# SyncE's queue order in the expert phase: raw W2, then the rows' move, then raw W1

## The edit

SyncE issues its transfers in program order on one queue. Before, an expert's turn on SyncE was: raw W2 of the next expert, move of the rows of the first block, moves of the further blocks, raw W1 of three experts ahead. After, raw W1 of three experts ahead stands right behind the move of the first block, and the moves of the further blocks follow it. For expert 0 there is no W1 at its end any more: W1 of expert 3 now follows the first move of expert 1, and W1 of expert 4 follows expert 1's last move, as before. SyncE's loop over the experts is unrolled; the other engines keep theirs.

```diff
-            def raw_w1_next(e, s):
+            def raw_w1_next(e):
 
-                sp.wait_ge(w1_lo_dve, 4 * e + 7)
-                raw(0, e + 3, raw_w1[s], raw_w1_in[s])
+                sp.wait_ge(w1_lo_dve, 4 * e - 5)
+                raw(0, e, raw_w1[e % 2], raw_w1_in[e % 2])
...
-            def expert(e, s, ahead):
+            def expert(e):
 
                 first, end = block_range(sp, e)
-                if not (isinstance(e, int) and e == 0):
-                    if ahead > 0:
+                if e > 0:
+                    if e + 1 < E:
                         raw_w2_next(e + 1)
                     step(first)
+                    if e == 1:
+                        raw_w1_next(3)
+                    elif e + 3 < E:
+                        raw_w1_next(e + 3)
                 rest(sp, first, end, step)
-                if ahead > 2:
-                    raw_w1_next(e, 1 - s)
+                if e == 1:
+                    raw_w1_next(4)
 
             sp.wait_ge(tables, 1)
-            expert(0, 0, 3)
-            with sp.Fori(1, E - 4, 2) as ee:
-                expert(ee, 1, 3)
-                expert(ee + 1, 0, 3)
-            expert(E - 3, 1, 2)
-            expert(E - 2, 0, 1)
-            expert(E - 1, 1, 0)
+            for e in range(E):
+                expert(e)
```

## What the kernel has to compute

```python
for b in range(B):
    prev_e = -1
    for s in range(S):
        fresh_e = int(np.argmax(logits[b, s]))
        if s == 0 or local_gate[b, s] < 0.5:
            e = fresh_e
        else:
            e = prev_e if prev_e >= 0 else fresh_e
        prev_e = e
        ls = logits[b, s] - logits[b, s].max()
        p = np.exp(ls)
        p /= p.sum() + 1e-09
        h = np.maximum(x[b, s] @ w1[e], 0.0)
        out[b, s] = p[e] * (h @ w2[e])
```

## Where the time went without the edit

| what | value |
|---|---|
| time, median of 3 runs | 422.95 us (419.13 to 422.97) |
| time of the profiled execution | 423.83 us |
| its span | 421.6 us |
| TensorE matmul busy | 403.9 us, 96% |
| ScalarE busy | 210.9 us, 50% |
| VectorE busy | 238.3 us, 57% |
| granted TensorE clock, mean | 0.989 of full speed |
| granted clock in the slice from 242.4 to 253.0 us | 0.6 (tenths of full speed) |
| starts of two matmuls in a row at 241 us, at 248 us | 0.23 us, 0.43 us apart |
| raw transfers of 1 MB in all | 32, of 8.5 us (28) and 7.8 us (4) from issue to landing |
| largest rate in a slice of the span | 414 GB/s |
| relus (`hs`) of the first half, block by block, from 229 us | 229.29, 245.27, 259.69, 271.50, 283.32, 295.13, 308.50, 322.26, 334.06, 345.88, 357.72, 369.54, 381.38, 393.22, 405.08 |
| experts' first blocks among these | 229.29 (1), 295.13 (2), 308.50 (3), 345.88 (4), 369.54 (5), 393.22 (6), 405.08 (7) |

### Its profile

One profiled execution on the slowest core, in us unless ns is written; L12 is line 12 of the kernel. 1 busy time (PEld: TensorE's weight loads), 2 busy tenths in 40 slices (PEclk: granted clock), 3 DMA queues, 4 the chain that ended last, 5 costly groups with the idle time before them and its releaser, 6 DMA issues.

```text
span 421.6 us, 7386 instructions
## 1 busy us (share of the span) xinstructions
PE 403.9 (96%) x2637; PEld 335.9 (80%) x2638; DVE 238.3 (57%) x310; ACT 210.9 (50%) x293; POOL 95.7 (23%) x103
## 2 busy tenths in 40 slices
PE   7999999999999999999999969999988999999992
PEld 3888799887889987878788758888766887888882
DVE  4788739982004978686387232117783265656760
ACT  2334678670115765561557142226764275656750
POOL 3344872000000000027421022221121212203230
PEclk9999999999999999999999969999999999999998
DMA  8999900000520009555347942324886367593730
GB/s 292 405 413 414 378 2 2 0 2 0 200 100 0 2 0 382 217 201 163 119 159 248 405 155 75 100 98 171 336 287 233 128 250 281 161 397 116 260 99 27
DMA packets 29162, 76.68 MB, mean 182 GB/s; under 512 B 5007, under 2 KB 14991, under 8 KB 24784
## 3 DMA queue, kind: packets, MB, share of 16 engines
q1 hardware_dynamic: 25936, 67.79, 42.3%
q0 software_dynamic: 2912, 8.13, 6.5%
q10 hardware_dynamic: 288, 0.41, 0.3%
HBM read 62.94 MB, written 14.68 MB: 184 GB/s over the span
## 4 chain that ended last, share of the span: by engine, by line
PE 75%; DMA 14%; SPq 4%; issue 3%; ACT 1%; POOL 1%; DVE 0%; POOLq 0%; ACTq 0%; DVEq 0%
PE ps L1042 20%; PE ps L1045 20%; PE ps L1046 20%; DMA raw_w<-w_exp 5%; DMA xg<-x_rows,gnow 3%; DMA x_block<-xg 3%; PE ps L1074 3%; PE ps L1316 3%; PE ps L1095 3%; PE ps L1092 2%; DMA kv<-qkv 2%; PE ps L1141 1%; PE ps L1058 1%; SPq L397 1%; SPq L365 1%
## 5 line engine op out<-in xcount | busy, mean ns | idle before, releaser
L953 DVE TENSOR_TENSOR wx<-raw_w,wx 128x1024 fp32r<-128x1024 f32 x56 | 65.1, 1216 | 19.8 <-ACT wx L618 19.8
L972 DVE TENSOR_TENSOR hT<-ps,hT 128x512 fp32r<-128x512 f32 x34 | 23.5, 692 | 73.7 <-ACT hT L676 71.1
L618 ACT CAST wx<-raw_w 128x1024 fp32r<-128x1024 f32 x56 | 55.4, 1051 | 18.1 <-DMA raw_w<-w_exp 18.1
L1045 PE MATMUL ps<-wx,xT 128*128 128x512 f32 x136 | 55.3, 406 | 0.0
L1045 PE MATMUL ps<-wx,hT 128*128 128x512 f32 x136 | 54.7, 402 | 0.0
L1042 PE MATMUL ps<-wx,xT 128*128 128x512 f32 x136 | 53.9, 397 | 0.0
L1042 PE MATMUL ps<-wx,hT 128*128 128x512 f32 x136 | 53.8, 396 | 0.0
L1046 PE MATMUL ps<-wx,xT 128*128 128x512 f32 x136 | 53.6, 394 | 0.0
L1046 PE MATMUL ps<-wx,hT 128*128 128x512 f32 x136 | 53.2, 391 | 0.0
L1042 PE MATMUL ps<-x,win 128*128 128x384 f32 x128 | 43.2, 337 | 0.0
L1046 PE MATMUL ps<-x,win 128*128 128x384 f32 x128 | 42.8, 334 | 0.0
(11 more groups left out here) (165 smaller groups left out, 715.6 us busy)
## 6 DMA issues: line engine op xcount, KB each, us to landing
raw_w<-w_exp SPq DMA_DIRECT2D x28, 1024.0 KB, 8.5
qk<-qkv SPq DMA_DIRECT2D x7, 768.0 KB, 9.8
x_block<-xg SPq DMA_DIRECT2D x17, 256.0 KB, 2.1
xq<-x_block SPq DMA_DIRECT2D x68, 64.0 KB
raw_first<-w_exp SPq DMA_DIRECT2D x4, 1024.0 KB, 7.8
kv<-qkv SPq DMA_DIRECT2D x4, 768.0 KB, 11.2
x_rows<-x2n SPq DMA_DIRECT2D x11, 256.0 KB, 2.8
kv<-qkv SPq DMA_DIRECT2D x7, 384.0 KB, 10.7
```

The source lines that it names most:

```text
L618: nc.scalar.copy(wx[:, slot, 0, c], raw).then_inc(wx_hi[w], 1)
L953: nc.vector.tensor_tensor(wx[:, slot, 1, c], raw, wx[:, slot, 0, c].bitcast(F32), ALU.subtract).then_inc(w2_lo_dve if w else w1_lo_dve, 1)
L972: nc.vector.tensor_tensor(lo, psHT[:, 512 * a:512 * a + 512], hi.bitcast(F32), ALU.subtract).then_inc(hT_done, 1)
L1045: mm(o, ll, rh, start=False, stop=False)
```

## Forecast, written ahead of the run

In the expert phase TensorE runs back to back unless in-order ScalarE is late with a relu. Removing losses of 4.2 + 2.6 = 6.8 us from 422.95 gives 416.2 us; predicted 416.3 us, range 413.5 to 420.5.

## Timing with the edit

The edit saved 1.4% of the run time.

The changed kernel took 416.22 us in the median of 6 runs (415.39 to 416.78), against 422.96 us (419.13 to 423.49) before: ratio 0.9855 with a 95% interval of 0.9819 to 0.989. By the medians that is 6.7 us less. The ratio is taken over the single executions and is not the quotient of the medians (0.9841); by the ratio the gain is 6.1 us. The profiled execution took 416.06 us with a span of 413.9 us, where the one before took 423.83 us with a span of 421.6 us; the mean granted clock rose from 0.989 to 0.994. The six executions of the kernel before spread over 4.4 us, and its profiled execution was longer than each of them, so the 7.8 us between the two profiled executions are more than the change is worth.

What follows compares the result with a forecast made beforehand.

Steps and rivals of the forecast that it cites:

- With W2 first ... both losses go: Expert 1's blocks: expert 2's W2 issued at about 231.7, landing at 236 to 237, saves 4.2 + 2.6 = 6.8 us.
- The lower clock goes with the gap: Block after the stalled one: matmuls start 0.43 instead of 0.23 us apart; that 2.6 us loss goes too.
- What stays: At one-block experts the order stays: four transfers at 306.77, the 5.45 us wait at 319.77, the order before expert 2.
- The way to the other side: Mid-expert W1 delays next gather and move in experts 3 and 4 by 6 to 10 us each: 428 us; slower 0.05.

## Review

### Why the prediction was right in its number, and half right in its reason

The prediction was 416.3 us, range 413.5 to 420.5, and the kernel took 416.22 us, against 422.96 us before. The direction and the size are right.

**Main cause, as the runs show it.** In expert 1's second block two in-order engines each wait for data from SyncE's one queue, and the 2 MB of W1 (the first layer's weights) of expert 3, not used before 288 us, stood ahead of both. ScalarE waits for the first half of expert 2's W2 (the second layer's weights), with the relu behind it; VectorE waits for the rows of the next block, which SyncE moves to memory and back in quarters, with the low part of the hidden rows behind it. The order of these three on the queue was varied, each time with SyncE's loop over the experts unrolled:

| order on the queue | ratio to before |
|---|---|
| W1, W2, move (as before) | 0.9975 |
| W2, W1, move | 1.0014 |
| move, W1, W2 | 1.0142 |
| W2, move, W1 | 0.9851 |

Only with both ahead of W1 is all of the time gained; W2 ahead alone gives nothing. The third order does not leave W2 where it was: SyncE waits for the move, and W2 came 6.4 us later than before. Against the unrolled kernel with the old order the last one is 0.9851 / 0.9975 = 0.9876 (two sets of runs, each against its own kernel before), 1.2% or about 5.2 us, and unrolling gives about 1.0 us more (0.25%).

**"With W2 first ... both losses go": this step failed as it was put.** It held the late W2 for the only cause of the 4.2 us that one block lost. Its numbers were right: W2 out at 231.29 (said: 231.7), landed at 236.27 (236 to 237), relu at 241.32 (241.1). But with W2 brought ahead of W1 alone, and the move still behind both, the kernel took 421.36 us against 421.35 us before: the relu came at 241.16, then VectorE waited 5.94 us for the rows and TensorE stood 3.58 us. In the trace of before, this second wait looked harmless, since it overlapped the first: VectorE waited only 1.29 us for the quarters there, as its own block was already 4 us late. The sum came out because the change also puts the move ahead of W1, which the prediction counted for nothing. That is luck as far as the reason goes.

**The lower clock goes with the gap: right in the traces.** Before, TensorE stood 3.92 us and then ran at a granted clock of 0.54 from 246 to 252 us, matmuls starting 0.43 us apart instead of 0.23; in the changed kernel it has no gap there and the clock is 1.00. Of the 8.0 us between the two traces' expert phases (229.29 to 405.08 against 229.47 to 397.30), 4.1 us are the first block's gap and 2.6 us the block after it. The Trainium skill, page "TensorE: Matmul & The Clock Gate", section "Part 1: The HAM clock gate", gives 426.7 ns between starts of back-to-back 512-column matmuls on the cold array and 215.7 ns on the warm one; the trace agrees for the first (0.43 us) and shows 0.23 us for the second. But 2.6 us is the price in one execution: with the old order unrolled, the block after the gap lost 1.6 us in the trace, and 4 of 12 executions show a mean granted clock (0.996 or 0.997) like that of the changed kernel.

**"What stays": right for one wait, wrong for the other.** The prediction named two losses at experts with one block that would stay. The loss before expert 3's first block did (13.60 us instead of 13.37 us). The loss in expert 3's second block did not: 12.00 us instead of 13.76 us. The order of the queue is the same there, but the prediction held that unrolling SyncE's loop does nothing. The four issues there took 4.38 us in the loop and 2.86 us with the loop unrolled and the old order, where that block took 12.22 us and the whole kernel 0.9975 of before. The block's length goes with how late the last of the four is issued: 0.67 to 0.87 us after the block's relu in the changed kernel and in four other unrolled orders (12.00 to 12.36 us), 1.53 us after it with the move first (13.20 us, unrolled too), and 2.65 us after it in the kernel before (13.76 us).

**The size.** By the ratios the gain is 6.1 us, about 1 of it from unrolling (0 to 2 by the interval) and about 5.2 us from the order of the queue, where 6.8 us was forecast from a profiled execution of 423.83 us that was longer than all six timed ones. The forecast's total is right partly because a term that was sized too high and a term that was left out nearly cancel.

**The way to the other side**, W1 in mid-expert delaying the next moves in experts 3 and 4, is no cost that the times show: with W1 of experts 5, 6 and 7 put back to the ends the kernel took 416.01 us, with them in mid-expert 416.11 us on the same chip. The delay is real. Behind W1 of expert 3 a move's second leg went out at 253.01, 5.9 us after the first, but VectorE then waited 0.59 us and TensorE not at all; in expert 3 it was 3.6 us in one trace of the changed kernel and 5.5 us in the other. In the second a block took 12.35 us in place of 11.8, but there ScalarE had waited for the transfer of an earlier block's output, not for rows. That is a third deadline close by: behind W1 of expert 3 ScalarE waited 5.14 us for such a transfer, until 252.12, and had only 0.35 us to spare before the relu at 253.16.

**Still open.** With 1 MB of W1 back ahead of W2 the ratio was 0.9923, halfway. Its profiled execution lost only 1.1 us at the full clock; three of the ten took 420.36 us and more at lower mean clocks, and no trace of those is there. Nor is there one of the old order in its short executions.

### What to carry to other kernels

When one transfer is found late, list all that stand behind the same one in the same queue, and the date at which each is needed: a wait that is short in the trace may be short only because another stall hides it. Order a shared queue by the date of first use, large transfers without a near date last, and count the issuing engine's own loop overhead where its issues stand close to a deadline. When a change has two parts, do each alone before the gain is put down to one, and check in the trace that the run moved nothing else: here W2 ahead alone gained nothing (1.0014), the move ahead of everything made W2 later still (1.0142), and both ahead of W1 gained 1.2%. Where executions of one kernel spread, a loss read from one profile is that execution's loss.

### What the runs showed of the hardware

- A move of 256 KB issued 0.2 us after the last of 4 MB on the same queue took 13.7 us to its second leg, one issued 3.2 us after the last of 4 MB took 9.5 us, one behind 2 MB 8.2 us, and one alone 2.0 us.
- GpSimd's gather of a block's rows took 7.2 us to land where SyncE began to issue 1 MB transfers 0.3 us after it, and 3.7 us where they began 1.6 us after it.
- Gaps of TensorE of 0.84, 1.46 and 2.21 us left the granted clock at 1.00; gaps of 3.58, 3.60, 3.92 and 10.97 us were each followed by a stretch at the lower level (0.72, 0.67, 0.54 and 0.65 in windows of 5 or 6 us).
- Four issues of 1 MB took SyncE 4.38 us across the back edge of its loop and 3.35 us inside the loop's body; unrolled, they took 2.79 to 3.30 us at the first place and 2.79 to 2.85 us at the second.
